# Residual rows turned by VectorE blocks and SBUF-to-SBUF transfers instead of TensorE transposes

## The edit

The rows are no longer turned by TensorE. VectorE transposes each of the three channel tiles of a stretch in blocks of 32x32 (`turn`, into `turned`), and SyncE then issues 16 transfers from SBUF to SBUF, each of 32 partitions with 9 pieces of 32 floats per partition, which put the blocks in place in `xrows`. `yt` now lies in the three tiles of `cv`, and `turned` where `yt` lay. The first tile of `proj2` waits for the copies to `yt` only. The statistics stand three tiles later in the plan and wait for the transfers.

```diff
-        mlp += [("z", 0), ("yt", 0), ("z", 1)] + [("row", j) for j in range(TPW)] + [("z", 2)]
+        mlp += [("z", 0), ("yt", 0), ("z", 1)] + [("turn", c) for c in range(CT)] + [("z", 2)]
...
-            if f == LAG + 2:
+            if f == LAG + 5:
                 mlp += [("stat", j) for j in range(TPW)]
...
-        yt = scratch[:, cut(CT * W)].rearrange("p (c s) -> p c s", c=CT)
+        turned = scratch[:, cut(CT * W)].rearrange("p (j c q) -> p j c q", j=TPW, c=CT)
...
         cv = sb("cv", [P, LAG, W])
+        yt = cv
...
+            def move_rows(g):                                    # SyncE
+                sp.wait_ge(blocks_turned, (g + 1) * CT)
+                sp.wait_ge(stored, 16 * rows(g, 0))
+                for i in range(NQ):
+                    for j in range(NQ):
+                        held = turned[j * Q:(j + 1) * Q, :, :, i * Q:(i + 1) * Q]
+                        to = xrows[i * Q:(i + 1) * Q, :, :].rearrange("p j (c q) -> p j c q", c=CT)[:, :, :, j * Q:(j + 1) * Q]
+                        sp.dma_start(to, held).then_inc(rows_moved, 16)
...
             for n in range(1, NCHUNK):
                 load_keys(n)
...
+                g, first = divmod(n - AHEAD - 2, NCH // NW)
+                if g >= 0 and first == 0:
+                    move_rows(g)
             load_values(NCHUNK - 1)
+            move_rows(NWIN - 1)
...
                     if what == "hid":                            # ScalarE
+                        if n < LAG:
+                            act.wait_ge(blocks_turned, g * CT)
...
-                    elif what == "row":                          # ScalarE
-                        act.wait_ge(row_turned, rows(g, n + 1))
-                        if n == 0:
-                            act.wait_ge(stored, 16 * rows(g, 0))
-                        nc.scalar.activation(xrows[:, n, :], ps_acc[n][:, 0:C], ACT.Copy).then_inc(row_copied, 1)
...
+                    elif what == "turn":                         # VectorE
+                        dve.wait_ge(yt_done, g * CT + n + 1)
+                        dve.wait_ge(rows_moved, 16 * NQ * NQ * g)
+                        nc.vector.transpose(turned[:, :, n, :], yt[:, n, :].rearrange("p (j q) -> p j q", j=TPW)).then_inc(blocks_turned, 1)
                     elif what == "stat":
-                        dve.wait_ge(row_copied, rows(g, n + 1))
+                        dve.wait_ge(rows_moved, 16 * NQ * NQ * (g + 1))
...
-            def row(g, j):                                       # TensorE
-                pe.wait_ge(yt_done, g * CT + CT)
-                for c in range(CT):
-                    ins = pe.transpose(ps_acc[j][:, c * P:(c + 1) * P], yt[:, c, j * P:(j + 1) * P], ident[:, :])
-                ins.then_inc(row_turned, 1)
...
                 if f == 0:                                       # proj2
-                    pe.wait_ge(row_copied, rows(g, TPW))
+                    pe.wait_ge(yt_done, g * CT + CT)
```

More of the change, by code:

```diff
@@ L278, in gated_attention_conv_mlp_kernel @@
         yt_done = sem("yt_done")
-        row_turned = sem("row_turned")
-        row_copied = sem("row_copied")
+        blocks_turned = sem("blocks_turned")
+        rows_moved = sem("rows_moved")
         stats_done = sem("stats_done")
@@ L841, in run @@
             def run(g, plan):
-                stages = {"small": turn_small, "a": a, "qk": qk, "sc": scores, "kt": turn_keys, "out": outputs, "upd": update, "hid": hid, "proj": proj, "row": row,
+                stages = {"small": turn_small, "a": a, "qk": qk, "sc": scores, "kt": turn_keys, "out": outputs, "upd": update, "hid": hid, "proj": proj,
                           "z": z, "proj2": proj2, "piece": mean}
```

## The program it belongs to

```python
# q, k, v, alpha: (4, 8, 768, 48)
for t in range(S):
    state = alpha[:, :, t, :, None] * state + np.einsum('bhd,bhe->bhde', k[:, :, t], v[:, :, t])
    y[:, :, t] = np.einsum('bhd,bhde->bhe', q[:, :, t], state)
x = y.transpose(0, 2, 1, 3).reshape(B, S, 384)

h = np.maximum(x @ w_in, 0.0)                 # 384 -> 1024
conv_out = sum(conv_w[k] * hp[:, k:k + S, :] for k in range(3))   # hp: h padded by one row
x = (h * sigmoid(conv_out)) @ w_out           # 1024 -> 384

mu, var = mean(x), mean((x - mu) ** 2)        # of each row
xn = (x - mu) / np.sqrt(var + 1e-06) * g_ln
out = x + np.maximum(xn @ w_ch1, 0.0) @ w_ch2 # 384 -> 1536 -> 384
```

## The kernel as it stood

| | before |
|---|---|
| median time, us | 704.22 |
| profiled execution: time / span, us | 706.01 / 704.3 |
| TensorE matmul busy, us (share) | 665.3 (94%) |
| VectorE busy, us (share) | 454.6 (65%) |
| ScalarE busy, us (share) | 237.9 (34%) |
| mean granted TensorE clock | 0.981 |
| chain that ended last: TensorE / VectorE | 70% / 21% |
| the 72 transposes of `row`, busy us | 9.6 |
| the 24 row copies of ScalarE, busy us | 10.0 |
| the 24 row statistics of VectorE (bn_stats), busy us | 13.2 |

### Its profile

How to read it: one execution, slowest core, us unless ns; L and a number is a source line. 1 busy time by engine, 2 the same in 40 slices (tenths; PEclk the granted TensorE clock), 3 DMA queues, 4 the chain that set the end, 5 groups by cost and what they waited for, 6 DMA issues and landing times.

```text
span 704.3 us, 12776 instructions
## 1 busy us (share of the span) xinstructions
PE 665.3 (94%) x5309; PEld 630.8 (90%) x5309; DVE 454.6 (65%) x879; ACT 237.9 (34%) x479; POOL 82.8 (12%) x108
## 2 busy tenths in 40 slices
PE   6767699999999999999999999999999999999997
PEld 5556689999999999999999999999999999999897
DVE  6965975659575786658565795757656695518522
ACT  3324543215422343115422344124422154115410
POOL 2455700100010000100010000100001000100000
PEclk9979799999999999999999999999999999999999
DMA  6755302221022301212022300223022200000000
GB/s 158 175 140 141 107 1 46 46 45 36 2 46 47 78 1 20 53 30 70 1 47 47 79 0 3 46 46 79 1 46 47 64 5 13 1 1 34 1 0 34
DMA packets 109380, 32.30 MB, mean 46 GB/s; under 512 B 100591, under 2 KB 108554, under 8 KB 109322
## 3 DMA queue, kind: packets, MB, share of 16 engines
q1 hardware_dynamic: 99840, 18.88, 13.8%
q10 hardware_dynamic: 9482, 12.60, 5.4%
HBM read 26.75 MB, written 4.72 MB: 45 GB/s over the span
## 4 chain that ended last, share of the span: by engine, by line
PE 70%; DVE 21%; issue 4%; ACT 2%; DMA 2%; ACTq 0%; DVEq 0%
PE bank L795 7%; DVE cv L590 7%; PE bank L820 7%; PE bank L796 7%; PE bank L801 7%; PE bank L815 7%; PE bank L816 7%; DVE cv L597 4%; PE bank L675 3%; PE bank L698 3%; DVE g_lo L603 3%; PE bank L708 3%; PE bank L768 2%; DVE g_hi L601 2%; PE bank L773 2%
## 5 line engine op out<-in xcount | busy, mean ns | idle before, releaser
L620 DVE SCALAR_TENSOR_TENSOR g_lo<-bank,g_hi 128x384 fp32r<-128x384 f32 x96 | 52.7, 549 | 139.9 <-ACT g_hi L491 139.9
L491 ACT ACTIVATE g_hi<-bank 128x384 fp32r<-128x384 f32 x96 | 47.3, 493 | 216.6 <-PE bank L801 216.6
L795 PE MATMUL bank<-x_hi,w_ch_hi 128*128 128x384 f32 x288 | 101.9, 354 | 0.6 <-ACT x_hi L474 0.6
L590 DVE SCALAR_TENSOR_TENSOR cv<-h,small_t,cv 128x384 f32<-128x384 f32 x128 | 83.3, 655 | 22.8 <-ACT cv L466 16.0
L815 PE MATMUL bank<-w_ch_hi,g_hi 128*128 128x384 f32 x288 | 97.7, 339 | 0.0
L796 PE MATMUL bank<-x_hi,w_ch_lo 128*128 128x384 f32 x288 | 97.2, 338 | 0.0
L816 PE MATMUL bank<-w_ch_lo,g_hi 128*128 128x384 f32 x288 | 96.5, 335 | 0.0
L396 POOL TENSOR_SCALAR_AFFINE_SELECT sc<-sc 128x512 f32<-128x512 f32 x48 | 29.5, 638 | 482.7 <-ACT sc L444 482.7
L566 DVE RECIPROCAL k_hat<-decay 128x128 f32<-128x128 f32 x96 | 83.6, 917 | 2.1 <-PE bank L684 1.8
L768 PE MATMUL bank<-g_hi,w_out_hi 128*128 128x384 f32 x192 | 67.7, 353 | 15.3 <-DVE g_hi L601 15.3
L747 PE MATMUL bank<-xt_hi,w_in_hi 128*128 128x386 f32 x192 | 66.0, 344 | 1.7 <-ACT h L462 1.0
(11 more groups left out here) (84 smaller groups left out, 1139.7 us busy)
## 6 DMA issues: line engine op xcount, KB each, us to landing
a_in<-in_alpha_dram SPq DMA_DIRECT2D x24, 192.0 KB, 4.2
k_in<-in_k_dram SPq DMA_DIRECT2D x24, 192.0 KB, 2.7
q_in<-in_q_dram SPq DMA_DIRECT2D x24, 192.0 KB, 3.4
v_in<-in_v_dram SPq DMA_DIRECT2D x24, 192.0 KB, 3.8
scratch<-in_moe_w_ch_dram ACTq DMA_DIRECT2D x12, 384.0 KB, 3.5
out_dram<-scratch ACTq DMA_DIRECT2D x24, 192.0 KB, 3.6
scratch<-in_moe_w_in_dram ACTq DMA_DIRECT2D x6, 256.0 KB, 4.4
scratch<-in_moe_w_out_dram ACTq DMA_DIRECT2D x4, 384.0 KB, 3.4
```

Of the source, the lines that this page charges most:

```text
L590: nc.vector.scalar_tensor_tensor(out=cv[:, n % LAG, :], in0=h[:, tiles1(g, n) % NH, w + tap:w + tap + W], scalar=taps[:, tap, n:n + 1], in ...
L795: pe.matmul(dst, hi[:, wcols], x2_hi[:, c, :], start=c == 0, stop=False)
```

## Expected

TensorE was taken as the bound where the transposes act. From 704.2 us, 8 x 0.96 = 7.7 us came off, giving 696.5 us; small stalls made it 696.9 us, range 694.5 to 703.5 us.

## Measured

Slower: a run takes 2.8% more time than it did.

The kernel with the change takes 724.26 us (median of 4 runs, 723.86 to 726.79) against 704.13 us for the kernel before (median of 4 runs, 704.02 to 706.07): a ratio of 1.0283, with a 95% interval from 1.0263 to 1.0303. It is slower by 20 us. The profiled execution took 726.79 us, its span is 725.1 us.

A forecast was written before the change was run, and what follows sets the result against it.

The forecast's parts named there:

- small stalls: Across the kernel, possible short waits that trim the gain, taking the forecast from 696.5 us to 696.9 us.
- The term of the transposes: TensorE, second half of each of eight stretches: removing nine transposes saves 0.96 us each stretch, 7.7 us in all.
- The turns of VectorE: Three 128x384 operations a stretch, about 1.6 us together, held by a 2.08 us VectorE idle before the third tile's low part.
- The 0.77 us of slack: Between keys ready (281.29 us) and their scores on TensorE (282.06 us): shrinks to about 0.25 us, no or small stall.
- VectorE's next work behind the turns: The third tile's low part on VectorE: starts some 0.45 us earlier rather than 0.96 us.
- A slow turn: VectorE at 1.5 us a turn: keys 2.4 us later, net 1.6 us lost in seven stretches, about 715 us.
- the price of the issues: SyncE's queue ahead of the next loads: sixteen smaller issues take 4 to 6 us, values land 1 to 2 us later at worst.
- The margin: Values landed at 284.1 us before the change and are wanted on TensorE at 287.17 us, so the delay fits.

## Looking back

### Why the prediction was wrong

The main cause of the loss: the sixteen transfers that put a stretch's blocks in place were issued on SyncE's queue ahead of the loads of the next chunks. The sixteen issues held that queue for 10.4 to 12.1 us in a stretch (one of the eight spans of 384 rows), some 0.7 us each, and in seven stretches TensorE then waited, 20.8 us in all, for the values (the v of the next chunk). With these sixteen issues put behind the loads, and nothing else changed, the kernel took 697.5 us on a chip where the kernel before took 705.4 us.

- Forecast was 696.9 us: 704.2 us, less 0.96 us for the transposes in each of eight stretches, and 0.4 us back for small stalls. The term of the transposes was right. From the outputs of one chunk to the scores of the next, the steps that hold the transposes went from 14.15 us to 13.18 us, and the kernel with the sixteen issues put behind the loads gains 7.9 us, where 7.7 us were forecast.
- The turns of VectorE were estimated at 1.6 us for three, from other operations of that shape. They took 1.49 us, in an idle time that was there. The 0.77 us of slack between the keys, which VectorE makes ready, and their scores on TensorE did not shrink to 0.25 us as forecast: the keys were ready at 287.13 us and the scores began at 287.89 us, 0.76 us later. VectorE's next work behind the turns (the low part of the second MLP's third tile) started 0.76 us earlier, counted from the outputs before it, where 0.45 us were forecast, and a shorter idle time of VectorE behind it (0.14 us instead of 0.30 us) made up the rest. A slow turn, at 1.5 us each, was named as the strongest way to a slower kernel; a turn took 0.54 us, and the loss came by another way.
- The step that failed is the price of the issues. "Sixteen smaller issues should take 4 to 6 us" was scaled down from one load of 192 KB, whose issue took 0.78 us; no row showed that a smaller transfer is issued faster, and 16 x 0.78 us unscaled would have been 12.5 us. In the runs the issue's price hardly followed its size: the medians are 612 ns for 36 KB in 288 pieces, 591 ns for 4 KB in 32 pieces, and 0.58 to 0.75 us for the loads of 192 KB that stand behind another. So it was 10.4 to 12.1 us instead of 4 to 6 us, and in the third stretch the values were issued 5.5 us later than before, counted from the transposes of the queries and keys, where they were forecast to land 1 to 2 us later at worst.
- The margin was read too wide besides. In the kernel before, the values landed at 284.1 us, and the forecast set that against the products that read them (287.17 us). But the kernel's text has the wait ahead of the products with the state, which come just before (286.49 us), and all this moves up by another 0.96 us once the transposes are gone. That leaves some 1.4 us. Even the 3.1 us of the forecast would not have held 5.5 us.
- The clock was left out. Behind four of the seven waits TensorE's granted clock had a mean of 0.56 to 0.61 over 3.8 us, which cost some 6.2 us more. In the kernel whose sixteen issues moved a ninth of the data the waits were 13.9 us in all, 0.87 to 2.91 us each, the clock stayed full, and it took 710.3 us. A late load that leaves TensorE idle is thus paid for twice in some cases.
- The row statistics placed three tiles later in the plan, put alone into the kernel before, changed nothing: a ratio of 0.9983 (0.9964 to 1.0002).

The Trainium skill, page "Perfetto Trace Analysis", section "What "DMA-bound" means", describes this case: when the track of the engine that issues transfers is solid with them, that window is the generation of descriptors, not the movement of data. The trace agrees: for 10.42 us SyncE's queue is full, while the DMA engines are 30.5% busy. The same section says that large descriptors are what matters then. The pieces of the row moves were of 128 bytes in every run, so larger ones were not tried; fewer of them, a ninth, shortened an issue by 21 ns only, while a quarter of the issues held the queue for 2.56 us instead of 10.42 us.

### What to carry to other kernels

Count the issues of a queue before its bytes: here small transfers held the queue for about the same time each, whether of 4 KB or of 36 KB, and what stood behind them in that queue waited, even with the DMA engines mostly idle (30.5% busy). Moving work off a busy engine onto transfers can pay, if they are issued where the queue is idle: look for the gap between the last load that may start and the next one, and put them there. And a wait on the engine that bounds the kernel should be priced with the clock behind it, not by its length alone.

### What the runs showed of the hardware

- The time that one issue of a transfer holds SyncE's queue: 612 ns (median of 128) for 36 KB in 288 pieces of 128 bytes, 591 ns for 4 KB in 32 pieces. In the kernel with the change the loads of 192 KB took 0.37 us (median) for the keys, which mostly come first behind idle time, and 0.58, 0.75 and 0.70 us for the queries, values and decays, which mostly follow others; the longest took 1.76 us.
- VectorE's transpose in blocks of 32x32 of a 128x384 tile in float32 took 536 ns (median of 24), about as long as its other operations of that shape (546 ns, the mean of the tiles' low parts). The 36 KB transfers within SBUF landed 1.9 us (median) after their issue.
- In the kernel with the change TensorE's granted clock fell to half behind waits of 3.1, 2.7, 4.1 and 4.1 us, and stayed full behind waits of 2.8, 2.5 and 1.5 us of the same kernel, and behind one of 2.9 us in the kernel with a ninth of the data. The length of the wait alone does not tell; what else decides was not tried.
